# Side work of a fused attention and MLP kernel placed between the steps of its cosine chain

### What does this kernel compute?

```python
# chunked attention: 8 batches, 8 heads, 9 chunks of 64 positions
scores = scale * q_c @ k_c.T
attn = exp(scores - max(scores))
attn = attn / (sum(attn) + 1e-09)
x = attn @ v_c                      # 4608 tokens x 512
# first MLP: 512 -> 2048 -> 512
h = x @ moe_w_in
g = h * cos(h)
x = g @ moe_w_out
# second MLP: 512 -> 1024 -> 1024 -> 512
a, b = x @ moe2_w1, x @ moe2_w2
out = ((a * b) @ moe2_w3) @ moe2_w_out
```

### What does the change do?

In the first stage, weight units, x2 sums, attention's copies, the maximum, the subtraction and the end of softmax stand at other places of the tile loop on ScalarE and VectorE, at partly other tiles, and the stores follow in the new order. The four x2 sums of 128 x 1024 are eight of 128 x 512. Before the last stage, the low parts of its first four tiles stand among the last group's additions. Cut to its core:

```diff
-UNIT_AT = {2: 0, 3: 1, 6: 2, 7: 3, 10: 4, 11: 5, 12: 6, 14: 7}
-SUM_AT = {7: 0, 10: 1, 11: 2, 12: 3}
+UNIT_AT = {0: 0, 2: 1, 3: 2, 6: 3, 7: 4, 10: 5, 11: 6, 14: 7}
+SUM_AT = {6: 0, 7: 1, 10: 2, 13: 3}
-T_AT = {2: 0, 3: 1, 6: 2, 7: 3}
+T_AT = {1: (0,), 2: (1,), 3: (2, 3), 5: (4,), 9: (5,), 11: (6,), 14: (7,)}
...
 # ScalarE, first_mlp
                     count_turns(t, f)
+                    if step == SCORE and f > 0:
+                        copy_attn(t + 1, f // 4 - 1)
+                    if parity and f in UNIT_AT:
+                        group_unit_hi(t, UNIT_AT[f])
...
                     g_split_hi(t, f)
-                    if step == ATTEND:
+                    if f == F1 - 1 and not last:
                         copy_attn(*unit)
...
-                    if parity and f in UNIT_AT:
-                        group_unit_hi(t, UNIT_AT[f])
...
 # VectorE, shift is split in score_max and shift, normalise in row_inverse and normalise
             def x2_sum(t, q, n):
-                b11, b21 = x2_even[:, 0:2, :], x2_even[:, 2:4, :]
-                b12, b22 = out_st[:, 0:2, :], out_st[:, 2:4, :]
+                k, before = n % 2, 8 * q - 8
+                b11, b21, b12, b22 = x2_even[:, k, :], x2_even[:, 2 + k, :], out_st[:, k, :], out_st[:, 2 + k, :]
...
 # VectorE, first_mlp
                     if step == SOFTMAX:
-                        normalise(*unit)
+                        row_inverse(*unit)
...
+                    if step == SCORE and f > 0:
+                        score_max(*unit)
+                    if parity and f in UNIT_AT:
+                        group_unit_lo(t, UNIT_AT[f])
                     times_cos(t, f)
+                    if step == SOFTMAX:
+                        normalise(*unit)
+                    if step == SCORE and f > 0:
+                        shift(*unit)
+                    if parity == ODD and f in T_AT:
+                        for n in T_AT[f]:
+                            x2_sum(t, q, n)
+                    if parity and f in SUM_AT:
+                        group_sum(t, SUM_AT[f])
                     g_split_lo(t, f)
...
-                    if step == SCORE:
+                    if step == SCORE and f == 0:
+                        score_max(*unit)
                         shift(*unit)
-                    if parity == ODD and f in T_AT:
-                        x2_sum(t, q, T_AT[f])
-                    if parity and f in UNIT_AT:
-                        group_unit_lo(t, UNIT_AT[f])
-                    if parity and f in SUM_AT:
-                        group_sum(t, SUM_AT[f])
...
 # VectorE, last group before the last stage
                     u11(i)
+                    if last:
+                        tile_split_lo(0)
                     add_v(gr)
+                    if last:
+                        tile_split_lo(1)
```

More of the change, by code:

```diff
@@ L401, in store_sum @@
                 pair = (t - 3) // 2
-                sp.wait_ge(x2_sums, 4 * pair + n + 1)
+                sp.wait_ge(x2_sums, 8 * pair + 2 * n + 2)
                 if n == 0:
@@ L418, in first_stage @@
                 load_v(t + 1, 0)
+                if ready_group is not None:
+                    store_unit(ready_group, 0)
                 if t == 1:
@@ L433, in first_stage @@
                     return
-                store_unit(ready_group, 0)
                 if odd:
                     store_sum(t, 0)
+                store_unit(ready_group, 1)
                 load_v(t + 1, 1)
                 load_kq(t + 1, 2)
-                store_unit(ready_group, 1)
+                store_unit(ready_group, 2)
                 if odd:
                     store_sum(t, 1)
-                store_unit(ready_group, 2)
+                store_unit(ready_group, 3)
+                store_unit(ready_group, 4)
+                load_v(t + 1, 2)
+                load_kq(t + 1, 3)
                 if odd:
                     store_sum(t, 2)
-                load_v(t + 1, 2)
-                load_kq(t + 1, 3)
-                store_unit(ready_group, 3)
+                store_unit(ready_group, 5)
+                store_unit(ready_group, 6)
+                load_v(t + 1, 3)
                 if odd:
                     store_sum(t, 3)
[L450 to L453, removed]
+                store_unit(ready_group, 7)
             def load_ready(c):
@@ L1077, in first_mlp @@
                     g_split_hi(t, f)
-                    if step == ATTEND:
+                    if f == F1 - 1 and not last:
                         copy_attn(*unit)
-                    if f == F1 - 1 and not last:
                         act.wait_ge(attn_sb, 4 * (t + 2))
@@ L1284, in spread, with score_max @@
                 return heads(col).unsqueeze(3).broadcast_to([P, 2, CB // 2, CHUNK])
-            def shift(b, j):
+            def score_max(b, j):
                 i, u = buffers(b, j), 4 * b + j
@@ L1293, in shift @@
                 nc.vector.tensor_reduce(heads(stats[:, i, 0, :]), score_banks[i], AX_X, ALU.max).then_inc(row_max, 1)
+            def shift(b, j):
+                i, u = buffers(b, j), 4 * b + j
                 positive(dve, probs_t, freed(b, j))
@@ L1298, in shift, with row_inverse @@
                                         ALU.subtract).then_inc(shifted, 1)
-            def normalise(b, j):
+            def row_inverse(b, j):
                 i, u = buffers(b, j), 4 * b + j
@@ L1310, in normalise @@
                 nc.vector.reciprocal(stats[:, i, 1, :], stats[:, i, 2, :]).then_inc(row_inv, 1)
+            def normalise(b, j):
+                i, u = buffers(b, j), 4 * b + j
                 dve.wait_ge(row_inv, u + 1)
@@ L1328, in _ @@
                 weight_lo(n)
+            score_max(0, 0)
             shift(0, 0)
@@ L1334, in _ @@
                     if step == SCORES_AT[j] and j > 0:
+                        score_max(0, j)
                         shift(0, j)
                     if step == SCORES_AT[j] + 1:
+                        row_inverse(0, j)
                         normalise(0, j)
@@ L1386, in x2_sum @@
             def x2_sum(t, q, n):
-                b11, b21 = x2_even[:, 0:2, :], x2_even[:, 2:4, :]
-                b12, b22 = out_st[:, 0:2, :], out_st[:, 2:4, :]
-                if n == 0:
+                k, before = n % 2, 8 * q - 8
+                b11, b21, b12, b22 = x2_even[:, k, :], x2_even[:, 2 + k, :], out_st[:, k, :], out_st[:, 2 + k, :]
+                if n < 2:
                     dve.wait_ge(x2_sb, KT * t)
@@ L1393, in x2_sum @@
                     nc.vector.tensor_tensor(b11, b12, b11, ALU.subtract).then_inc(x2_sums, 1)
-                elif n == 1:
-                    dve.wait_ge(x2_sums, 4 * q - 3)
+                elif n < 4:
+                    dve.wait_ge(x2_sums, before + k + 1)
                     nc.vector.tensor_tensor(b12, b22, b12, ALU.subtract).then_inc(x2_sums, 1)
-                elif n == 2:
-                    dve.wait_ge(x2_sums, 4 * q - 2)
+                elif n < 6:
+                    dve.wait_ge(x2_sums, before + k + 3)
                     dve.wait_ge(x2_stored, 16 * KT + 4 * 16 * q - 2 * 16)
@@ L1401, in x2_sum @@
                 else:
-                    dve.wait_ge(x2_sums, 4 * q - 1)
+                    dve.wait_ge(x2_sums, before + k + 5)
                     nc.vector.tensor_tensor(b21, b21, b22, ALU.subtract).then_inc(x2_sums, 1)
@@ L1453, in _ @@
                 a_times_b(f)
[L1454 to L1459, removed]
+                if f in (1, 2):
+                    for n in range(4 * f - 4, 4 * f):
+                        x2_sum(LAST + 1, BLOCK_PAIRS, n)
                 if f == 5:
@@ L1560, in u_t4, with tile_split_lo @@
                 nc.vector.tensor_tensor(a[2], a[1], res_b[3], ALU.subtract).then_inc(ut4_done, 1)
+            def tile_split_lo(e):
+                dve.wait_ge(tile_hi, e + 1)
+                split_lo(parts4[e % PARTS4][:, 1, :], raw4[e % RAW4], parts4_32[e % PARTS4][:, 0, :], tile_lo)
             for j in range(2):
@@ L1612, in _ @@
                 else:
+                    last = gr == GROUPS3 - 1
                     add_u2(gr)
@@ L1615, in _ @@
                     u11(i)
+                    if last:
+                        tile_split_lo(0)
                     add_v(gr)
+                    if last:
+                        tile_split_lo(1)
                     add_c22(gr)
                     add_u3(gr)
+                    if last:
+                        tile_split_lo(2)
                     u22(i)
                     add_c12(gr)
+                    if last:
+                        tile_split_lo(3)
                     u12(i)
@@ L1628, in _ @@
                         u_t4(i)
-            def tile_split_lo(e):
-                dve.wait_ge(tile_hi, e + 1)
-                split_lo(parts4[e % PARTS4][:, 1, :], raw4[e % RAW4], parts4_32[e % PARTS4][:, 0, :], tile_lo)
             def add_y(e):
@@ L1674, in _ @@
                     add_y(e - PARTS4)
-                if e < TILES4:
```

(3 more changed lines are left out.)

### What does the profiler show before the change?

One profiled execution on the slowest core, in us unless ns is written; L12 is line 12 of the kernel. 1 busy time (PEld: TensorE's weight loads), 2 busy tenths in 40 slices (PEclk: granted clock), 3 DMA queues, 4 the chain that ended last, 5 costly groups with the idle time before them and its releaser, 6 DMA issues.

```text
span 1508.4 us, 22215 instructions
## 1 busy us (share of the span) xinstructions
PE 1449.0 (96%) x8400; PEld 1170.2 (78%) x8400; DVE 1055.1 (70%) x1712; ACT 676.4 (45%) x1130; POOL 0.7 (0%) x7
## 2 busy tenths in 40 slices
PE   7899999998998999989999989999999999999998
PEld 5778788876776877767777768887888888878887
DVE  6577766767776676766677765537797979757775
ACT  5566655556555555556555543311111111134442
POOL 0000000000000000000000000000000000000000
PEclk9999999999999999999999999999999999999999
DMA  8521111223323214232132235463252525868774
GB/s 300 189 85 56 54 38 56 91 77 114 111 93 107 99 51 166 79 113 92 71 119 103 99 143 195 168 215 120 101 186 99 194 98 195 289 218 276 245 248 140
DMA packets 91238, 207.10 MB, mean 137 GB/s; under 512 B 8944, under 2 KB 10992, under 8 KB 90352
## 3 DMA queue, kind: packets, MB, share of 16 engines
q1 hardware_dynamic: 86640, 195.07, 37.2%
q10 hardware_dynamic: 4480, 10.49, 1.9%
HBM read 121.63 MB, written 83.89 MB: 136 GB/s over the span
## 4 chain that ended last, share of the span: by engine, by line
PE 54%; DVE 23%; ACT 12%; issue 9%; DMA 1%; ACTq 0%; DVEq 0%; SPq 0%
PE banks L662 18%; PE banks L664 18%; PE banks L663 18%; DVE g_buf L1368 5%; DVE r_buf L1353 5%; DVE r_buf L1351 4%; ACT r_buf L1013 3%; ACT hidden_parts L949 3%; ACT x_raw L985 3%; DVE r_buf L1356 3%; DVE x_parts L1268 1%; DVE stats L1293 1%; DVE stats L1304 1%; DVE ready_unit L1268 1%; DVE raw L1378 1%
## 5 line engine op out<-in xcount | busy, mean ns | idle before, releaser
L662 PE MATMUL banks<-x_parts,weights 128*128 128x512 f32 x868 | 350.0, 403 | 18.5 <-DVE x_parts L1268 15.4
L663 PE MATMUL banks<-x_parts,weights 128*128 128x512 f32 x868 | 340.0, 392 | 0.0
L664 PE MATMUL banks<-x_parts,weights 128*128 128x512 f32 x868 | 340.0, 392 | 0.0
L662 PE MATMUL banks<-hidden_parts,weights 128*128 128x512 f32 x692 | 271.3, 392 | 0.2
L663 PE MATMUL banks<-hidden_parts,weights 128*128 128x512 f32 x692 | 270.2, 391 | 0.0
L664 PE MATMUL banks<-hidden_parts,weights 128*128 128x512 f32 x692 | 270.0, 390 | 0.0
L662 PEld LDWEIGHTS banks<-x_parts,weights 128*128 128x128 f32 x868 | 163.6, 188 | 67.1 <-DVE x_parts L1268 20.0
L1013 ACT ACTIVATE r_buf<-r_buf,half_pi 128x512 f32<-128x512 f32 x144 | 104.3, 724 | 231.3 <-DVE r_buf L1356 230.9
L664 PEld LDWEIGHTS banks<-x_parts,weights 128*128 128x128 f32 x868 | 163.7, 189 | 35.3
L663 PEld LDWEIGHTS banks<-x_parts,weights 128*128 128x128 f32 x868 | 164.1, 189 | 31.4
L1268 DVE TENSOR_TENSOR hidden_parts<-g_buf,hidden_parts 128x512 fp32r<-128x512 f32 x144 | 99.7, 692 | 107.5 <-ACT hidden_parts L949 107.5
(11 more groups left out here) (132 smaller groups left out, 1735.3 us busy)
## 6 DMA issues: line engine op xcount, KB each, us to landing
ready_weights<-ready_unit SPq DMA_DIRECT2D x48, 512.0 KB, 2.7
kq_buf<-kq SPq DMA_DIRECT2D x34, 512.0 KB, 4.7
weights<-ready_weights SPq DMA_DIRECT2D x32, 512.0 KB, 3.3
x_raw<-u_ops SPq DMA_DIRECT2D x56, 256.0 KB, 3.6
raw<-u_ops SPq DMA_DIRECT2D x56, 256.0 KB, 3.6
x_raw<-x_ops SPq DMA_DIRECT2D x19, 512.0 KB, 4.0
v_buf<-vT SPq DMA_DIRECT2D x34, 256.0 KB, 3.8
weights<-ready_weights ACTq DMA_DIRECT2D x16, 512.0 KB, 6.0
```

Source lines behind the costliest of these rows:

```text
L662: nc.tensor.matmul(out, w_h, x_h, start=first, stop=False)
L663: nc.tensor.matmul(out, w_h, x_l, start=False, stop=False)
L664: return nc.tensor.matmul(out, w_l, x_h, start=False, stop=last)
```

### How long did it take before?

| What | Before |
|---|---|
| median of 3 runs | 1511.04 us (1507.51 to 1511.10) |
| profiled execution, its own time | 1510.23 us |
| its span | 1508.4 us |
| PE busy | 1449.0 us (96%) |
| DVE busy | 1055.1 us (70%) |
| ACT busy | 676.4 us (45%) |
| granted TensorE clock | 0.993 |
| turns, ACT, mean | 595 ns |
| angle reductions 1, 2, DVE, mean | 681 and 692 ns |
| cosine, ACT, mean | 724 ns |
| product, DVE, mean | 685 ns |
| cast of the high part, ACT, mean | 620 ns |
| low part, DVE, mean | 692 ns |

### Faster or slower?

The kernel now needs 2.8% less time.

The changed kernel took 1467.45 us (median of 4 runs, 1466.4 to 1468.62) beside 1511.07 us before: a ratio of 0.9722, with a 95% interval of 0.9708 to 0.9736. The profiled execution took 1467.24 us with a span of 1465.3 us, 43.1 us less than the 1508.4 us of before.

A forecast was written before the change was run, and what follows sets the result against it. VectorE's serial chain was taken to set six first-stage blocks, TensorE the other. At best 51.9 us gained, less 9 us for double-filled gaps and loop restarts, counted as 43 us: 1468 us, range 1457 to 1486.

The forecast's parts named there:

- the alternating chain of ScalarE and VectorE: First stage: VectorE's serial chain sets the six blocks with weight preparation, 622.50 us; TensorE sets the one without, 95.10 us.
- VectorE's side work behind the low part: First stage: VectorE work behind the low part adds to the chain; moved into cosine and cast gaps, 32 a block.
- weight pieces and softmax pieces both lie on the path: First stage: weight preparation adds 8.2 us in one block; softmax and x2 sums come on top, nearly all on the path.
- each block falls to 95.10 us at best: Six first-stage blocks: at best each matches the block without weight preparation, 622.50 - 6 x 95.10 = 51.9 us gained.
- the deductions: Six blocks: 9 us off for about four two-piece gaps a block, some 0.7 us each beyond the gap, and loop restarts.
- the restart of the loop's body: First stage: starting the loop's body again costs TensorE something no reordering hides; no separate size, within the 9 us.
- the early low parts of the last stage: Before the last stage: early low parts, with the second stage's split sums, stay under 1 us.
- The strongest way to a slower kernel: First stage: high parts await stores, 2.7 us; 18 units holding the cosine cost 48.6 us, ending near 1517 us; slower: 0.03.

### Why was the prediction right, and where it was right by luck?

The time was forecast as 1468 us and came out at 1467.45 us (before 1511.07 us). The main cause is the one that was named: before the change, the alternating chain of ScalarE and VectorE set the first stage's blocks 2 to 7, and the change took side work out of it, until TensorE set them (its share of the chain that ended last rose from 54% to 87%). Those six blocks fell from 622.50 to 588.26 us, which is 34.2 us of the 43.1 us by which the profiled span fell. With VectorE's side work, the units' high parts and attention's copies all put back, and everything else kept, they took 626.22 us and the whole kernel 1505.02 us beside 1506.44 us before: these moves carry the first stage's gain.

Step by step:

- **That VectorE's side work behind the low part lengthens the chain: right, and moving it (with the units' high parts) was enough.** With attention's copies alone left at their old place the kernel took 1468.05 us and the six blocks 588.27 us, so the whole gain came without them. The forecast did not name the copies, and their move gives about half by itself: with VectorE's work and the high parts put back but the copies at their new place, the six blocks took 606.30 us, against 626.22 us with the copies back too. On ScalarE a copy of 1.50 us stood between the cast of a tile and the high part of a weight unit, three times a block; VectorE waited for that high part, 21.1 us in six blocks, and could not begin the next tile. Moving the copy behind the next tile's turns took this down to 2.2 us; moving the high part ahead of the cosine, with the copy left, to 7.3 us. Either move parts the two, so their worth does not add: the copies' move is worth 19.9 us in the old order and next to nothing in the new. Whether the weight pieces moved alone, with copies and softmax in their old places, give the whole gain was not run.
- **That weight pieces and softmax pieces both lie on the path: true of each while the other stays, not of their sum.** With only the weights and sums put back the kernel took 1476.92 us and the six blocks 594.94 us; with only the softmax pieces put back 1462.17 and 583.23 us; with both put back (copies moved) 1482.81 and 606.30 us. So moving the softmax pieces gains 11.4 us of the six blocks as long as the weights stand in their old place, and loses 5.0 us once they have left. With all moved, normalisation behind the product ends later, and TensorE's transposes wait for it once a block. Only 2.0 of the 5.0 us are clear of the variation between executions.
- **That each block falls to 95.10 us at best, so at most 51.9 us: the bound held, the deductions did not.** 9 us were taken off for about four gaps a block with two pieces, 0.7 us each, and for restarts of the loop's body. The gaps alone would be 16.8 us in six blocks by those terms, so the 9 us do not follow from them. 17.7 us were missing in fact, and none of it shows at the gaps: by the tables of tiles five of the cast's gaps get two pieces in an odd block, which forms x2 sums, and one in an even block, and block 3 took 96.17 us where block 2 took 96.10 us. What is missing is 6.3 us because blocks take about 96.15 instead of 95.10 us, and 11.3 us for two restarts (101.86 and 101.78 us beside 96.17 us). Part of the 6.3 us is the late normalisation: with the softmax pieces put back block 2 took 95.10 us, and blocks 3, 5 and 7 took 95.80 to 95.88 us.
- **That the restart of the loop's body costs TensorE something which no reordering hides: seen and undersized, and a slower chain did hide part.** At blocks 4 and 6 TensorE stands idle for 3.4 us with no other engine to wait for, and then runs at a granted clock of 0.50; in block 4 it is back at 1.00 from 460 us. The Trainium skill ("TensorE: Matmul & The Clock Gate", Part 1: The HAM clock gate) says that the array's clock is halved by default and released by activity; this trace agrees, with 0.50 after that idle time and 1.00 from 460 us. The restart costs 5.7 us in block 4: 3.0 us more idle time of TensorE than in block 3, and 2.7 us more busy time. Before the change blocks 4 and 6 took 103.50 and 103.85 us beside 102.10 us for block 2, the like block without a restart: 1.4 and 1.75 us. The restart was not free there: in block 6 ScalarE stood idle for 3.4 us before a tile's turns with no engine to wait for, on the chain that ended last. That all this is the loop's jump is read from where it stands (not at block 2, which enters the loop's first pass); no run took the loop away, and what the engines wait for is not shown. Large transfers run in the same stretch (250 GB/s while TensorE is idle in block 4), and no run told their part.
- **That the early low parts of the last stage stay under 1 us: wrong.** They are worth some 4 to 5 us: with them alone put back the kernel took 1470.26 us (0.9757 against 0.9722). They remove a 3.3 us wait of TensorE for the first such low part, which the trace of before has as well.
- **The strongest way to a slower kernel, a unit's high part that holds the cosine until the store before it has landed, did not come.** ScalarE does wait for a unit's store there, 15.3 us in 12 waits of up to 3.8 us over six blocks, but the chain had slack: in the same blocks turns waited 62.2 us for TensorE.

So the total holds because two errors met. The six blocks gave 34.2 us where 43 us were counted; the last stage gave 5.1 us where under 1 us was; and between the start and block 1, in block 1 and in block 8 the balance was 3.8 us (3.1 - 0.9 + 1.6). The start is not to be explained: block 1's mark stands anywhere from 157.2 to 161.3 us in the eight kernels profiled, whichever parts were undone.

### What carries over to other kernels?

When two engines pass a tile back and forth, list everything that either of them issues between two steps of the chain, on both engines; a copy on one can hold back the other through a cast that stands behind it. Savings on one such chain do not add, and end where the next engine sets the pace, so one part alone or one part undone measures a different worth of the same move. A piece that another engine waits for is not mere filler: the softmax pieces, moved into the gaps, saved 11.4 us while this chain set the pace and cost 5.0 us (2.0 us of it clear) once TensorE did, because TensorE needed their result. When the pace-setter changes, such a place is to be chosen anew.

### What did the runs show that was not expected?

A restart of the loop's body cost 5.7 us in a block (101.8 against 96.1 us): TensorE stood idle for 3.4 us, and then ran at half the clock for nearly 6 us. Before the change it cost 1.4 to 1.75 us over the like block without one; in one of the two it showed not on TensorE but as 3.4 us of idle ScalarE.

A wait of the same length was not always followed by the lower clock: behind a wait of 3.3 us in the last stage TensorE was granted 0.50 in the kernel before, and 1.00 in the profiled execution with the early low parts put back.

An order that puts all side work in its old place but spreads it over new tiles was no better than the old tables: 626.22 us for the six blocks against 622.50 us. What paid was where a piece stands in the chain; the new choice of tiles brought nothing by itself.
